# Block inverse scaled from one side and started from blocks of 8, a new order of steps, last stores on two queues

**Profiler page.** How to read it: one execution, slowest core, us unless ns; L and a number is a source line. 1 busy time by engine, 2 the same in 40 slices (tenths; PEclk the granted TensorE clock), 3 DMA queues, 4 the chain that set the end, 5 groups by cost and what they waited for, 6 DMA issues and landing times.

```text
span 922.2 us, 22420 instructions
## 1 busy us (share of the span) xinstructions
PE 851.8 (92%) x9952; PEld 710.5 (77%) x9952; DVE 460.7 (50%) x646; ACT 319.4 (35%) x523; POOL 183.1 (20%) x143
## 2 busy tenths in 40 slices
PE   3084998999999999999999999999999999999997
PEld 3084787777778778877878877888888888888886
DVE  5966986794993499349921112213232233323222
ACT  4320443244345444544454337542121211212111
POOL 1085322122223122322232224420000000000000
PEclk7566899999999999999999999999999999999999
DMA  9427203532443244323422237002020202010001
GB/s 297 136 61 184 61 19 109 150 124 54 122 110 115 63 120 114 104 79 105 132 86 62 53 104 274 1 27 76 1 69 1 69 1 69 0 35 1 21 16 34
DMA packets 51665, 75.12 MB, mean 81 GB/s; under 512 B 5616, under 2 KB 33136, under 8 KB 51184
## 3 DMA queue, kind: packets, MB, share of 16 engines
q1 hardware_dynamic: 48304, 72.11, 26.8%
q10 hardware_dynamic: 3264, 1.57, 0.7%
HBM read 54.79 MB, written 18.87 MB: 80 GB/s over the span
## 4 chain that ended last, share of the span: by engine, by line
PE 79%; DVE 12%; DMA 3%; issue 3%; ACT 1%; POOL 1%; SPq 1%; POOLq 0%; ACTq 0%; DVEq 0%
PE att L915 29%; PE hid L915 26%; PE acc L915 24%; DVE rw L738 2%; DVE rw L767 2%; DVE tb L742 1%; DVE rw L761 1%; DMA x_lo<-x_lo_scratch 1%; DVE rw L756 1%; DMA ka<-in_k_t 1%; DVE tb L771 1%; DMA w_raw<-in_w 1%; POOL act_lo L481 1%; DMA x_lo_scratch<-y_lo 1%; DVE gb L695 1%
## 5 line engine op out<-in xcount | busy, mean ns | idle before, releaser
L481 POOL TENSOR_TENSOR act_lo<-act,act_hi 128x512 fp32r<-128x512 f32 x96 | 132.3, 1379 | 386.6 <-ACT act_hi L502 386.6
L502 ACT ACTIVATE act_hi<-act 128x512 fp32r<-128x512 f32 x132 | 83.3, 631 | 245.0 <-DVE act L900 143.7
L915 PE MATMUL hid<-x_hi,w_in_hi 128*128 128x512 f32 x288 | 117.8, 409 | 7.9 <-DMA x_lo<-x_lo_scratch 7.8
L915 PE MATMUL acc<-act_hi,w_out_hi 128*128 128x512 f32 x288 | 117.2, 407 | 1.2 <-POOL act_lo L481 0.5
L915 PE MATMUL hid<-x_lo,w_in_hi 128*128 128x512 f32 x288 | 113.4, 394 | 0.0
L915 PE MATMUL hid<-x_hi,w_in_lo 128*128 128x512 f32 x288 | 113.3, 393 | 0.0
L915 PE MATMUL acc<-act_lo,w_out_hi 128*128 128x512 f32 x288 | 112.6, 391 | 0.0
L915 PE MATMUL acc<-act_hi,w_out_lo 128*128 128x512 f32 x288 | 112.4, 390 | 0.0
L900 DVE TENSOR_TENSOR act<-att,act 128x512 f32<-128x512 f32 x54 | 37.3, 692 | 137.1 <-PE att L915 137.1
L583 ACT ACTIVATE act<-hid 128x512 f32<-128x512 f32 x96 | 57.3, 597 | 129.3 <-PE hid L915 126.3
L915 PEld LDWEIGHTS hid<-x_hi,w_in_hi 128*128 128x128 f32 x288 | 54.8, 190 | 22.9 <-DMA x_lo<-x_lo_scratch 10.1
(11 more groups left out here) (129 smaller groups left out, 1465.1 us busy)
## 6 DMA issues: line engine op xcount, KB each, us to landing
kb<-in_k_t SPq DMA_DIRECT2D x24, 192.0 KB, 3.6
qb<-in_q_t SPq DMA_DIRECT2D x24, 192.0 KB, 3.5
bv<-in_v_tok SPq DMA_DIRECT2D x12, 384.0 KB, 3.1
kn<-in_k_tok SPq DMA_DIRECT2D x12, 384.0 KB, 3.7
x_hi_scratch<-y_hi SPq DMA_DIRECT2D x48, 96.0 KB, 2.7
x_scratch<-x_out SPq DMA_DIRECT2D x6, 768.0 KB, 3.5
out<-x_out SPq DMA_DIRECT2D x48, 96.0 KB, 2.2
ka<-in_k_t SPq DMA_DIRECT2D x22, 192.0 KB, 3.4
```

The costliest lines, as they stand in the source:

```text
L481: nc.gpsimd.tensor_tensor(act_lo[:, i % 2, :], act[:, i % 2, :], act_hi[:, i % 2, :].bitcast(F32), ALU.subtract).then_inc(gl_set, 1)
L502: return nc.scalar.activation(dst, src, ACT.Copy, scale=scale)
L915: return nc.tensor.matmul(dst, lhsT, rhs, start=start, stop=stop)
```

**Timings so far.**

| what | before |
|---|---|
| median of 3 runs | 922.55 us (920.12 to 923.33) |
| the profiled execution, its own time | 923.95 us |
| span in its profile | 922.2 us |
| mean granted clock of TensorE, share of full speed | 0.958 |
| PE busy | 851.8 us (92%) |
| DVE busy | 460.7 us (50%) |
| ACT busy | 319.4 us (35%) |
| POOL busy | 183.1 us (20%) |

**Reference program.**

```python
def _attn_ref(q, k, v, beta):              # (4, 8, 768, 48), beta (4, 8, 768)
    k_n = k / (np.linalg.norm(k, axis=-1, keepdims=True) + 1e-06)
    state = zeros((B, H, D, D))
    for t in range(S):
        kt, vt, bt = (k_n[:, :, t], v[:, :, t], beta[:, :, t, None])
        y[:, :, t] = einsum('bhd,bhde->bhe', q[:, :, t], state)
        v_old = einsum('bhde,bhd->bhe', state, kt)
        state = state + bt[:, :, :, None] * einsum('bhd,bhe->bhde', kt, vt - v_old)
    return y

def reference(...):
    x = attention output as (3072, 384)
    g = np.maximum(x @ w_in, 0.0) ** 2      # w_in (384, 2048)
    x = g @ w_out                           # w_out (2048, 384)
    h = max(x @ w1, x @ w2, x @ w3)         # each (384, 768), elementwise maximum
    return h @ w_out2                       # w_out2 (768, 384)
```

**Change tried.** The scaling of the key scores is by d*r on the rows alone, before and after the inverse, in place of a full 32x32 product of row and column factors (`prod`). The 16x16 diagonal blocks, which forward substitution made in 30 instructions for two blocks at once, are now made from four 8x8 blocks (14 instructions) and joined in nine instructions. The second half of the join of 16 to 32 reads a transposed copy (`bt`) of the lower 16x16 inverse. In the plan, each even half round has R, V, Q in place of R, Q, V, and each odd one Q, R, V; round 1's attention is laid among the steps 10 to 27 of the first tile's network, not 13 to 28; the estimates for VectorE's order follow. Of the last tile's eight stores, five are issued by SyncE and three by ScalarE.

```diff
--- before.py
+++ after.py
@@ -71,7 +71,7 @@
             gb = ab("gb", [P, BLK * BLK])
             tb = ab("tb", [P, BLK * BLK])
             rw = ab("rw", [P, BLK * BLK + BLK * BLK // 4])
-            prod = ab("prod", [P, BLK * BLK])
+            bt = ab("bt", [P, (BLK // 2) ** 2])
             tx = ab("tx", [P, UR, BLK])
             tt = ab("tt", [P, UR, CK])
             mt = ab("mt", [P, NG, NP, CK])
@@ -106,6 +106,7 @@
         z_raw = [z_raw0, z_raw1]
 
         QF = W_PARTS = 4
+        LAST_BY_SP = [(0, 1), (0, 1), (), (0,)]
         wo_v = w_out.rearrange("(f p) m -> p f m", p=P)
         pieces = [(w_in.rearrange("(k p) f -> p k f", p=P)[:, k, :], w_in_raw[:, k, :], w_in_hi[:, k, :], w_in_lo[:, k, :])
                   for k in range(KM)]
@@ -149,9 +150,12 @@
         yo_set = [sem("yo_even_set"), sem("yo_odd_set")]
 
         SUB = BLK // 2
+        EIGHT = BLK // 4
         QR = 4
-        N_ROWS = 2 * (SUB - 1)
-        N_INV = 1 + N_ROWS + 4 * (SUB // QR) + 1
+        N_ROWS = 2 * (EIGHT - 1)
+        N_EIGHT = N_ROWS + 1
+        N_SUB = N_EIGHT + 9
+        N_INV = N_SUB + 4 * (SUB // QR) + 1
         N_NORM = 8
         N_GB = 3
         N_ST = 2 * 2 * 2 * 16
@@ -167,7 +171,8 @@
                 if r == 1:
                     out[1], out[2] = out[2], out[1]
                 for s in (2 * r, 2 * r + 1):
-                    out += [("R", s), ("Q", s), ("V", s), ("Y", s), ("S", s)]
+                    out += [("R", s), ("V", s), ("Q", s)] if s % 2 == 0 else [("Q", s), ("R", s), ("V", s)]
+                    out += [("Y", s), ("S", s)]
                 return out
             return [("X", 0), ("lo", 0), ("lo", 1), ("lo", 2), ("T", 0), ("mask", 0), ("K", 2), ("V", 0), ("K", 3), ("Y", 0),
                     ("S", 0), ("Q", 1), ("R", 1), ("V", 1), ("root", 1), ("Y", 1), ("norm", 1), ("S", 1)]
@@ -198,7 +203,7 @@
         for t in range(NR):
             steps = feed(t)
             if t + 1 < NR:
-                begin, end = (13, 28) if t == 0 else (2, 27)
+                begin, end = (10, 27) if t == 0 else (2, 27)
                 steps = merged(steps, chain(t + 1), begin, end) + [("x", t + 1)]
             if t + 1 == NR:
                 for n in range(NW2):
@@ -225,22 +230,22 @@
 
 
 
-        def rows_us(i):
-            return 0.2 + 2 * i * i * 1.1e-3
-
         def inverse_work(r):
-            work = [("inv", r, 0, 1.2)]
-            for i in range(1, SUB):
-                work += [("inv", r, 2 * i - 1, rows_us(i)), ("inv", r, 2 * i, rows_us(i))]
+            us = [1.2]
+            for i in range(1, EIGHT):
+                us += [0.15 + 4 * i * i * 1.1e-3] * 2
+            us += [0.6, 0.6, 1.2, 0.3, 0.6, 0.6, 0.6, 0.6, 0.5]
             for m in range(4 * (SUB // QR)):
                 q = (m // 2) % (SUB // QR)
                 cnt = SUB - QR * q if m < 2 * (SUB // QR) else QR * q + QR
-                work.append(("inv", r, N_ROWS + 1 + m, 0.2 + 64 * cnt * 1.2e-3))
-            return work + [("inv", r, N_INV - 1, 1.2), ("tct", r, 0, 1.9)] + [("ttt", r, b, 1.9) for b in range(3)]
+                us.append(0.1 + 64 * cnt * 1.1e-3)
+            us.append(1.2)
+            return ([("inv", r, n, t) for n, t in enumerate(us)] + [("tct", r, 0, 1.9)]
+                    + [("ttt", r, b, 1.9) for b in range(3)])
 
         def vector_order():
             us = {"K": 1.2, "X": 2.4, "T": 2.4, "Q": 1.8, "R": 1.2, "V": 1.2, "S": 1.6, "Y": 2.4, "H": 2.05, "P": 2.05}
-            on_ve = {"norm": 4.4, "mask": 1.3, "X": 1.2, "T": 1.2, "Q": 1.4, "R": 1.1, "S": 1.1, "Y": 1.4, "weights2": 2.3, "split": 1.8}
+            on_ve = {"norm": 2.2, "mask": 1.3, "X": 1.2, "T": 1.2, "Q": 1.4, "R": 1.1, "S": 1.1, "Y": 1.4, "weights2": 2.3, "split": 1.8}
             out, todo, pe, ve = [], [], 4.0, 4.0
             free = {}
 
@@ -271,7 +276,7 @@
                     pe += 2.5 if w == ("X", 0) else us[what] * (2 if i < 2 and what not in "HP" else 1)
                 if what == "root":
                     flush(i, ("gather", 2))
-                    todo += [("norm", i, 0, 3.2)] * (i > 1) + inverse_work(i)
+                    todo += [("norm", i, 0, 2.2)] * (i > 1) + inverse_work(i)
                     free["norm" if i > 1 else "inv", i, 0] = max(pe, ve) + 1.0
                 elif what == "K" and i % 2 == 1:
                     todo += [("gather", i // 2, b, 1.9) for b in range(3)]
@@ -388,7 +393,7 @@
                 for s in range(NSUB):
                     sp.wait_ge(yo_set[s % 2], NSUB // 2 * t + s // 2 + 1)
                     j, g = s // 2, s % 2
-                    for b in range(NB):
+                    for b in range(NB) if t + 1 < NR else LAST_BY_SP[s]:
                         sp.dma_start(out_v[t, NB * g + b, j], res[CK * b:CK * b + CK, s, :]).then_inc(st_out, 16)
 
             transposed(ka, k_t, 0, ld_ka)
@@ -659,6 +664,16 @@
                 for s in range(0, NSUB, 2):
                     ae.wait_ge(acc2_p, NSUB * (NF2 * t + NF2 - 1) + s + 1)
                     copy(x_out[:, DM * s:DM * s + DM], acc2[s][:, 0:DM]).then_inc(yo_set[0], 1)
+                if t + 1 == NR:
+                    out_v = out.rearrange("(b r j t) m -> r b j t m", b=2 * NG, r=NR, j=2)
+                    res = x_out[:, :].rearrange("p (s m) -> p s m", s=NSUB)
+                    for s in range(NSUB):
+                        if len(LAST_BY_SP[s]) < NB:
+                            ae.wait_ge(yo_set[s % 2], NSUB // 2 * t + s // 2 + 1)
+                        for b in range(NB):
+                            if b not in LAST_BY_SP[s]:
+                                nc.scalar.dma_start(out_v[t, NB * (s % 2) + b, s // 2],
+                                                    res[CK * b:CK * b + CK, s, :]).then_inc(st_out, 16)
 
             hid2 = [att[0], att[1], att[2], hid[0]]
             acc2 = [acc[0], acc[1], acc[2], hid[1]]
@@ -716,39 +731,75 @@
                 ve.wait_ge(norms, base + 6)
                 nc.vector.tensor_tensor(d, r, betb[:, n, :], mul).then_inc(norms, 1)
                 ve.wait_ge(norms, base + 7)
-                nc.vector.tensor_tensor(prod[:, :].rearrange("p (i j) -> p i j", j=BLK),
-                                        d.rearrange("p (i o) -> p i o", o=1).to_broadcast([P, BLK, BLK]),
-                                        r.rearrange("p (o j) -> p o j", o=1).to_broadcast([P, BLK, BLK]),
-                                        mul).then_inc(norms, 1)
+                nc.vector.tensor_tensor(d, d, r, mul).then_inc(norms, 1)
 
             GW, KW = BLK * BLK, BLK * BLK + BLK * BLK // 4
             HALF = SUB * BLK + SUB
+            QUARTER = EIGHT * BLK + EIGHT
+            Z = GW
+
+            def scaled(src, signal):
+                by = rdb[:, 1, :].rearrange("p (i o) -> p i o", o=1).to_broadcast([P, BLK, BLK])
+                nc.vector.tensor_tensor(gb[:, :].rearrange("p (i j) -> p i j", j=BLK),
+                                        src[:, :].rearrange("p (i j) -> p i j", j=BLK), by, mul).then_inc(signal, 1)
 
             def invert(r, n):
                 base = r * N_INV
                 if n == 0:
                     ve.wait_ge(gb_set, N_GB * r + N_GB)
                     ve.wait_ge(norms, N_NORM * r + N_NORM)
-                    nc.vector.tensor_tensor(gb[:, :], gb[:, :], prod[:, :], mul).then_inc(inv_step, 1)
+                    scaled(gb, inv_step)
                     return
                 ve.wait_ge(inv_step, base + n)
                 if n <= N_ROWS:
                     i, reduce = (n + 1) // 2, n % 2 == 0
                     if not reduce:
-                        nc.vector.tensor_tensor(view(rw, KW, 0, (i * i, 2), (i, i), (1, i)),
-                                                view(tb, GW, 0, (HALF, 2), (BLK, i), (1, i)),
-                                                view(gb, GW, i * BLK, (HALF, 2), (0, i), (1, i)), mul).then_inc(inv_step, 1)
+                        nc.vector.tensor_tensor(view(rw, KW, 0, (i * i, 4), (i, i), (1, i)),
+                                                view(tb, GW, 0, (QUARTER, 4), (BLK, i), (1, i)),
+                                                view(gb, GW, i * BLK, (QUARTER, 4), (0, i), (1, i)), mul).then_inc(inv_step, 1)
                     else:
-                        nc.vector.tensor_reduce(out=view(tb, GW, i, (HALF, 2), (BLK, i)),
-                                                in_=view(rw, KW, 0, (i * i, 2), (i, i), (1, i)), op=ALU.add,
+                        nc.vector.tensor_reduce(out=view(tb, GW, i, (QUARTER, 4), (BLK, i)),
+                                                in_=view(rw, KW, 0, (i * i, 4), (i, i), (1, i)), op=ALU.add,
                                                 axis=AX_X, negate=True).then_inc(inv_step, 1)
                     return
                 if n == N_INV - 1:
-                    nc.vector.tensor_tensor(gb[:, :], tb[:, :], prod[:, :], mul).then_inc(inv_step, 1)
+                    scaled(tb, inv_step)
                     return
-                m = n - N_ROWS - 1
```

(37 more changed lines are left out.)

**Outcome.** New time over old: 0.9952, so close to no change.

The kernel after takes 917.57 us (median of 13 runs, 914.19 to 919.32), the kernel before 921.56 us in the runs beside it (919.63 to 923.33). The ratio is 0.9952, with a 95% interval of 0.9937 to 0.9967: 4.4 us faster, between 3.0 and 5.8 (4.0 us by medians). The forecast was 916.2 us, in a range of 912.8 to 919.8.

What follows compares the result with a forecast made beforehand. Round 0's bare chain, VectorE's inverse its largest link, bounds the kernel before about 94 us, TensorE later. Inverse 3.35, middle 1.2 and stores 1.8 sum to 6.35 us saved, so 916.2 us, range 912.8 to 919.8.

Steps and rivals of the forecast that it cites:

- what the stretch loses, the end loses: Round 0's attention before about 94 us: a bare chain with VectorE's inverse its largest link, so its savings reach the end.
- 3.35, all on the path: Round 0's inverse: 1.05 us from the product of factors, 0.65 from substitution, 1.65 from contiguous reads, all shortening the path.
- The middle, 1.2 us: Between 120 and 200 us TensorE idles 4.9 of 80 us; round 1's inverse some 6 us earlier was given 1.2 us.
- a right side would wait behind fewer steps: Round 1's steps start earlier and lie wider, so a right side waits less; part of the middle's 1.2 us.
- the way the forecast named to end slower: New order and earlier steps make TensorE wait, ending at about 929 us; chance of slower 0.04.
- query scores' masking just ahead of the result they feed: New half-round order: TensorE would wait about 1 us in each of ten half rounds; part of the slower case, chance 0.04.
- round 1's earlier steps overtaking their inverse: Round 1's steps would come before their inverse, costing 2 us more; part of the slower case, chance 0.04.
- The stores, 1.8 us: At the end, three stores fewer in SyncE's queue, at 0.62 us each, save 1.8 us.
- landing is unchanged: At the end, moving three stores off SyncE's queue saves 1.8 us of issue and leaves the stores' landing as it was.
- Durations from equal element counts: In the inverse, nine joining instructions timed like instructions of equal element counts: about 6.4 us.

**Why the prediction was nearly right, and where it was off.**

The forecast was 6.35 us faster: 3.35 us from the inverse of round 0, 1.2 us from TensorE's idle time in the middle, 1.8 us from the last stores. Measured were 4.4 us (3.0 to 5.8): the direction and the range held, the size was high by 2 us. The time itself came closer (917.57 us, 1.4 above the forecast) by luck: the forecast started from 922.55 us, the median of three runs of the kernel before, and 13 runs of it put that median at 921.56.

**The main cause is the shorter inverse of round 0,** which lies bare on the chain because TensorE has no network work until 91 us. From the start of the first gather (the transposes that feed the inverse) to the start of the inverse's own transpose took 38.1 us in four traces with the old inverse and 34.7 us in five with the new one: 3.4 us, as forecast (3.35). With the new plan and stores kept and the old inverse put back, together with the old durations by which VectorE's order is planned, the kernel was 6.6 us slower than the kernel after, slower even than the kernel before (ratio 1.0024); and with a further 6.9 us of the inverse left out it was 7.0 us faster than after by ratios (909.82 against 917.57 us by medians). At this size, what the stretch loses, the end loses: in its trace the part from the first network product to the last result is no shorter (822.66 us, and 821.81 with the whole inverse), though the later rounds' inverses are shorter too.

How much of the 4.4 us is the inverse's depends on the order in which the parts are added. Alone it gave 1.6 us; the stores on top of it gave 2.0 us and the two edits of the plan 0.8 us. Taken away last, the inverse takes 6.6 us with it, the stores 1.9 us. It is called the main cause because without it nothing is left of the gain. The new planned durations went with the inverse in every run; what they do alone was not tried.

**The step that was mis-sized: "3.35, all on the path".** The duration was right, what it brought under the old plan and stores was not: the new inverse alone measured 920.76 against 922.36 us, 1.6 us (0.2 to 2.9). The stretch behind the inverse, from its transpose to the first network product, took 44.1 to 46.7 us in four traces with the old inverse (mean 45.5) and 46.4 to 48.8 us in six with a shorter one (mean 47.2). That difference of 1.6 us would nearly account for what is missing, but the two ranges overlap, each trace is one execution, and what lengthens the stretch was not tried. Its variable parts are gaps in which TensorE waits for nothing the trace shows (3.6 to 6.1 us in the four, mean 4.7; 3.5 to 7.3 in the six, mean 5.6), a wait for a transfer of keys (0 to 1.2 us and 1.3 to 1.6 us), and the granted clock, which moves between half and full speed there (1.2 and 2.4 GHz). The trace of the inverse alone has the longest gaps of all, 7.3 us, 3.16 of them in one. The forecast's error was to take a fixed 3.35 us through a stretch that itself varies by more; whether the shorter inverse lengthens it, or chance did, stays open.

**The inverse is worth more than its own time under the new plan.** The forecast gave it 3.35 us at round 0 and the middle 1.2 us as if the two were independent. They are not. Round 1's steps now begin three network steps (6 us) earlier, and the first of them needs round 1's inverse. In the kernel before, that inverse was transposed by 125.4 us and used at 126.1. In the kernel after it is ready at 117.9 and used at 118.2. With the old inverse under the new plan TensorE waited 3.1 us for it. The edit of the range alone, made to the kernel before, gave 1.3 us slower (ratio 1.0014, 0.9997 to 1.0032); with the new inverse it gave 2.4 us faster (from a ratio of 0.9961 to 0.9935, the half rounds in the old order in both). The 3.4 us of round 0 and this wait of 3.1 us add up to the 6.6 us measured, but that is arithmetic and not shown: the traced execution was the fastest of its 12 (920.54 us, median 923.68), and where the others lost 3 us more was not seen.

**The middle, 1.2 us, came out near in sum, and that is luck.** Both plan edits together are worth 0.8 us by ratios (0.9961 without them, 0.9952 with), which is not clear of zero. From the first network product to the last result's copy is 1.16 us shorter in the trace of after, but the same stretch lies anywhere from 818.33 to 822.97 us in ten traces, so a pair of traces doesn't show it. By the ratios the 0.8 us is a gain of 2.4 us by the range and a loss of about 1.6 us by the new order: with R, Q, V restored the kernel took 915.86 us, the best full kernel measured. Its interval (0.9917 to 0.9954) overlaps that of after, so this loss is likely and not certain. The forecast held that a right side would wait behind fewer steps. The traces show the reverse for TensorE: with the query scores no longer between the old values and the new ones, it waits four times for VectorE's subtraction, 3.6 us in all, which the kernel before did not behind 90 us. All five traces with the new order have four such waits there, none of the five with the old order has any. Of the way the forecast named to end slower, query scores' masking just ahead of the result they feed did not come about (TensorE waited 0.2 us for it in all behind 90 us); its other part, round 1's earlier steps overtaking their inverse, did come about with the old inverse (waits of 1.3 and 3.1 us) and not with the new one.

**The stores, 1.8 us: right in the mechanism, a little high in the trace.** The last issue is over 1.59 us after the last data where it was 3.40, so 1.8 us earlier as forecast. From the last copy to the end of the span went from 5.45 to 4.05 us, only 1.4 us: "landing is unchanged" was off by 0.4, as from the last issue to the end of the span took 2.5 us where it was 2.1. With the eight stores back on one queue the kernel was 1.9 us slower by medians.

**Durations from equal element counts held.** The nine joining instructions took 6.3 us (23.51 to 29.83) where 6.4 was worked out from reductions and products of the same size. The strided product of 1024 elements took 1.90 us, that from the contiguous copy 1.24, the time of the 1024-element reduction. By the Trainium skill's page "SBUF — State Buffer" (the note on cachelines under "Door 1: The DMA port swizzle"), an access that crosses to a new 16-byte line pays a penalty; the trace agrees, 0.66 us for 1024 reads 128 bytes apart.

**What to carry to other kernels.**

A shorter piece on a bare chain also shortens the same piece wherever it feeds a later engine, so a faster producer and an earlier consumer should be tried together: here the earlier consumer alone measured 1.3 us slower (not clear of zero) and with the faster producer gained 2.4. Bundle such edits, but time each reordering by itself, since one that cost about 1.6 us stayed hidden behind the others. Where one stretch varies by 4.8 us over ten traces and another by 4.6, a pair of traces can't size a gain of 2; compare stretches that repeat (the inverse to 0.02 us) and leave the rest to medians. Where parts act on each other, as here, say of each gain whether it was measured by adding the part first or by taking it away last: for the inverse that was 1.6 and 6.6 us.

**What the runs showed of the hardware.**

VectorE's products and GpSimd's instructions hold each other up, VectorE's reductions stay as they are. In round 1's inverse of the kernel after (timeline: start us, us, instruction), two products take 1.49 and 1.88 us where the same two take 0.70 and 1.24 us in round 0:

```profile
107.15 1.49 DVE L818 TENSOR_TENSOR rw<-bt,rw 128x512 f32<-128x512 f32 x1
...
110.39 0.95 DVE L822 TENSOR_REDUCE tb<-rw 128x64 f32<-128x768 f32 x1
111.37 1.88 DVE L818 TENSOR_TENSOR rw<-bt,rw 128x1024 f32<-128x1024 f32 x1
```

GpSimd's instructions in the same stretch:

```profile
106.80 1.29 POOL L486 TENSOR_TENSOR act_lo<-act,act_hi 128x512 fp32r<-128x512 f32 x1 [2.78 <-ACT act_hi L507]
110.88 1.29 POOL L486 TENSOR_TENSOR act_lo<-act,act_hi 128x512 fp32r<-128x512 f32 x1 [2.79 <-ACT act_hi L507]
```

Both slow products began while GpSimd was at work, 0.94 and 0.80 us before it was done, and lost 0.79 and 0.64 us: nearly all that GpSimd had left. The reduction that overlaps the second GpSimd instruction took its usual 0.95 us. Overlap alone does not slow the product. Where the product is the first to start, it keeps its time and GpSimd's instruction takes 2.36 us in place of 1.29:

```profile
349.07 1.22 DVE L818 TENSOR_TENSOR rw<-bt,rw 128x1024 f32<-128x1024 f32 x1
349.09 2.36 POOL L486 TENSOR_TENSOR act_lo<-act,act_hi 128x512 fp32r<-128x512 f32 x1 [4.10 <-ACT act_hi L507]
```

So in these pairs the one that comes second waits. The recorded starts don't tell all of it: a product of 768 elements at 337.67 us keeps its 0.95 us although a GpSimd instruction is on record from 337.22, and there it is GpSimd's instruction that takes longer, 2.55 us. The Trainium skill's "GPSIMD Engine Reference" (section "1. Specifications") says that GpSimd shares its SBUF interfaces with VectorE and contends with its instructions of two SBUF inputs; the trace agrees.

Ahead of the last 16 products of round 0's second result TensorE stood still for 0.96 to 3.16 us over the ten traces. The chain of waits of the kernel before has it so, and then that with the inverse alone:

```profile
80.93 2.61 issue
83.54 0.80 PE att L915 x16
```

```profile
80.07 3.16 issue
83.22 0.80 PE att L965 x16
```

In both, one transfer of the instruction queue falls between 80 and 81 us (80.9 and 80.6). In all ten traces there is one such transfer ahead of the gap's end, and the 16 products start 2.3 to 2.8 us after it, whether the gap is 0.96 or 3.16 us long. That the gap is the wait for instructions is likely from this, and was not tested.

TensorE's granted clock changes within the stretch between round 0's inverse and the network. Windows of the kernel before (window, length, then busy us with the number of instructions of TensorE's matmuls, its weight loads, VectorE, ScalarE and GpSimd, then granted clock, DMA share, GB/s):

```profile
60.00:65.00 5.00, 3.89 (x136) 3.79 (x140) 1.00 (x2) 0.90 (x3) 3.61 (x3) 0.50 0.55 155
65.00:70.00 5.00, 4.80 (x185) 4.57 (x179) 2.75 (x5) 2.17 (x4) 4.81 (x5) 0.88 0.60 141
75.00:80.00 5.00, 3.77 (x140) 3.63 (x139) 3.09 (x2) 1.13 (x3) 5.00 (x6) 0.50 0.96 244
```

The granted clock is 1.2 GHz from 60 to 65 us, mostly 2.4 GHz in the next five, in which TensorE was busy 4.80 of 5 us, and again 1.2 GHz from 75 to 80, after gaps such as the 1.49 us one at 70.52. What that costs of the stretch was not separated from the gaps.
